# Paired row-product steps and an earlier TensorE warm-up in a convolution and two-expert-layer kernel

### Which function is being tuned?

```
out  = einsum('bshk,bskhg->bshg', softmax(weight_gen), 7-tap windows of x)   # causal, 8 heads
x    = out.reshape(14336, 192)
# layer 2: soft mixture, 8 experts x 4 slots
logits     = x @ phi                          # 32 columns
slot_input = softmax(logits, over tokens).T @ x
slot_out   = relu(slot_input @ w1[e]) @ w2[e]  # F = 1024
x          = softmax(logits, over slots) @ slot_out
# layer 3: one expert for each token
e_idx  = argmax(x @ w_gate, axis=1)
gate_w = softmax(x @ w_gate)[e_idx]
eom    = sigmoid(x @ w_output_gate)
out[t] = gate_w[t] * eom[t, e_idx[t]] * (relu(x[t] @ w1[e_idx[t]]) @ w2[e_idx[t]])
```

### What does the change do?

The row products are issued in pairs of steps: for each of the four groups, both steps' products follow each other before the next group's. The two hidden products that look ahead stand before the two products of the first group. The count at which the `rows_ps` semaphore stands after each step is redefined accordingly. ScalarE and VectorE empty the four PSUM banks behind the eviction of step 1 in place of partly ahead of it. Ten warm-up products in place of twelve are issued, before the waits for the first product and the constants in place of behind them.

```diff
--- before.py
+++ after.py
@@ -304,7 +304,13 @@
 
             if fc < 0:
                 return rows_count(blk - 1, fc + FC, s)
-            return blk * (FC - 1 + B) + (fc + 1 if fc < FC - 1 else FC + s)
+            if fc < FC - 2:
+                done = fc + 1
+            elif fc == FC - 2:
+                done = FC - 2 + B
+            else:
+                done = FC - 1 + s if s < B - 1 else FC - 1 + B
+            return blk * (FC - 1 + B) + done
 
 
         @block.sync
@@ -668,12 +674,10 @@
             def run_pass(n):
                 def step(b, par, first, last):
                     for fc in range(FC):
-                        if fc == 1 and not first:
-                            for s in range(B - 1):
-                                y_low(b - 1, 1 - par, n, s)
                         hi_half(b, fc, n)
                         if fc == 1 and not first:
-                            y_low(b - 1, 1 - par, n, B - 1)
+                            for s in range(B):
+                                y_low(b - 1, 1 - par, n, s)
                             y_high(1 - par)
                         if fc < 2 and first and isinstance(n, int):
                             w2_high(n, fc + 1)
@@ -820,11 +824,10 @@
                     nc.tensor.matmul(P_TOP, rep[:, :], neg_top[:, :], start=True, stop=True).then_inc(nt_ps, 1)
 
             pe.wait_ge(c_ready, 5)
+            keep_warm(10, p_logT)
             pe.wait_ge(rep_ready, 8)
             pe.wait_ge(ph_in, 64)
             pe.wait_ge(one_set, 1)
-            pe.wait_ge(tap, 1)
-            keep_warm(12, p_logT)
             chunk_loop(pe, step)
 
 
@@ -927,22 +930,26 @@
 
                 pe.wait_ge(ct_in[q % 2], FILL * (2 * n + q // 2 + 1))
 
-            def rows(b, par, fc, n, first):
+            def row_pair(b, par, fc, s, n, first):
+
                 i = (n * NBLK + b) * FC + fc
-                pe.wait_ge(lo_sb, i + 1)
-                for s in range(B):
-                    if first and fc == 0:
+                if s == 0:
+                    pe.wait_ge(lo_sb, i + 1)
+                    if first and fc % 2 == 0:
+                        pe.wait_ge(w2_lo[fc // 2], n + 1)
+                if fc == 0:
+                    if first:
                         pe.wait_ge(gs_lo, NG * n + s + 1)
-                    if fc == 0 and s < B - 1:
+                    if s < B - 1:
                         wait_for(pe, y_sb, (n * NBLK + b - 1) * B + s + 1)
-                    elif fc == 0:
+                    else:
                         wait_for(pe, yhi_sb, n * NBLK + b)
-                    nc.tensor.matmul(p_y[s][:, 0:2 * D], h_hi[:, fc % 4, s * P:(s + 1) * P], w2s[:, fc, :],
-                                     start=(fc == 0), stop=False)
-                    mm = nc.tensor.matmul(p_y[s][:, D:2 * D], h_lo[:, fc % 4, s * P:(s + 1) * P], w2s[:, fc, 0:D],
-                                          start=False, stop=(fc == FC - 1))
-                    if fc == FC - 1 or s == B - 1:
-                        mm.then_inc(rows_ps, 1)
+                nc.tensor.matmul(p_y[s][:, 0:2 * D], h_hi[:, fc % 4, s * P:(s + 1) * P], w2s[:, fc, :],
+                                 start=(fc == 0), stop=False)
+                mm = nc.tensor.matmul(p_y[s][:, D:2 * D], h_lo[:, fc % 4, s * P:(s + 1) * P], w2s[:, fc, 0:D],
+                                      start=False, stop=(fc == FC - 1))
+                if fc == FC - 1 or s == B - 1:
+                    mm.then_inc(rows_ps, 1)
 
             def run_pass(n):
                 wait_for(pe, y_sb, n * NBLK * B)
@@ -967,18 +974,22 @@
                 slot_weights(3)
 
                 def step(b, par, first, last, late=False, turn=False, quarter=0):
-                    for fc in range(FC):
-                        if first and fc % 2 == 0:
-                            pe.wait_ge(w2_lo[fc // 2], n + 1)
-                        if first and fc + 2 < FC:
-                            pe.wait_ge(gs_lo, NG * n + (fc + 2) // 2 + 1)
-                        if fc + 2 < FC:
-                            hidden(b, fc + 2, n, late)
+                    def ahead(fc):
+                        if fc < FC:
+                            if first:
+                                pe.wait_ge(gs_lo, NG * n + fc // 2 + 1)
+                            hidden(b, fc, n, late)
                         elif not last:
-                            if quarter and fc + 2 == FC:
+                            if quarter and fc == FC:
                                 filled(quarter, n)
-                            hidden(b + 1, fc + 2 - FC, n, late or turn)
-                        rows(b, par, fc, n, first)
+                            hidden(b + 1, fc - FC, n, late or turn)
+
+                    for fc in range(0, FC, 2):
+                        for s in range(B):
+                            for k in range(2):
+                                if s == 0:
+                                    ahead(fc + 2 + k)
+                                row_pair(b, par, fc + k, s, n, first)
 
                 step(0, 0, True, False)
                 step(1, 1, False, False, quarter=1)
@@ -1380,14 +1391,12 @@
                     if isinstance(n, int) and not first:
                         todo = gate_steps(b, par, n) + todo
                     for fc in range(FC):
-                        if fc == 1 and not first:
-                            for s in range(B - 1):
-                                y_row(b - 1, 1 - par, n, s)
                         lo_half(b, fc, n)
                         if fc < 2 and first and isinstance(n, int):
                             gs_low(n, fc + 2)
                         if fc == 1 and not first:
-                            y_row(b - 1, 1 - par, n, B - 1)
+                            for s in range(B):
+                                y_row(b - 1, 1 - par, n, s)
 
                         for _ in range(0 if fc < 2 else 3 if fc < 3 else 2):
                             if todo:
```

### Where does the old version spend its time?

The page is one execution under the profiler, slowest core; times in us unless marked ns, Lnnn a source line. Parts: engine busy times, 40 slices in busy tenths (PEclk is TensorE's granted clock), DMA queues, the critical chain, the costliest instruction groups (busy, mean ns, idle before and its releaser), DMA issues.

```text
span 549.5 us, 12632 instructions
## 1 busy us (share of the span) xinstructions
PE 526.1 (96%) x4064; PEld 475.2 (86%) x4064; DVE 440.3 (80%) x933; ACT 276.9 (50%) x645; POOL 154.1 (28%) x81
## 2 busy tenths in 40 slices
PE   2999999999999999999999999999999999999994
PEld 1889999899999568999998999988999999999994
DVE  6889999999999556677778777788777777777875
ACT  2143444444544644555565555565555565555652
POOL 5968888888782201200002000002000000000000
PEclk9999999999999999999999999999999999999998
DMA  8546557776320894420000700001700001000011
GB/s 254 175 160 191 177 182 220 240 208 196 117 102 1 265 216 116 109 85 30 29 29 29 191 29 29 29 29 45 177 29 29 29 29 58 29 29 29 30 58 34
DMA packets 36393, 55.46 MB, mean 101 GB/s; under 512 B 3212, under 2 KB 29068, under 8 KB 34696
## 3 DMA queue, kind: packets, MB, share of 16 engines
q1 hardware_dynamic: 36240, 54.76, 32.5%
q10 hardware_dynamic: 120, 0.28, 0.2%
HBM read 36.68 MB, written 11.01 MB: 87 GB/s over the span
## 4 chain that ended last, share of the span: by engine, by line
PE 87%; ACT 4%; DVE 3%; DMA 2%; issue 2%; ACTq 0%; SPq 0%; POOL 0%; DVEq 0%; POOLq 0%
PE bank L940 31%; PE bank L716 20%; PE bank L942 13%; PE bank L923 9%; PE bank L747 3%; PE bank L758 3%; PE bank L765 2%; ACT xcT L546 2%; ACT y_lo L656 2%; PE bank L784 1%; PE bank L859 1%; DVE y_all L1357 1%; PE bank L880 1%; DMA x_raw<-in_x 1%; DMA w2e<-in_moe_w 1%
## 5 line engine op out<-in xcount | busy, mean ns | idle before, releaser
L940 PE MATMUL bank<-w2s,h_hi 128*128 128x384 f32 x896 | 275.1, 361 | 1.4 <-DVE gs L1325 0.2
L942 PE MATMUL bank<-w2s,h_lo 128*128 128x192 f32 x896 | 224.4, 250 | 0.0
L1342 DVE SCALAR_TENSOR_TENSOR h_lo<-bank,h_hi 128x512 fp32r<-128x512 f32 x224 | 154.9, 692 | 42.5 <-ACT h_hi L666 35.1
L666 ACT ACTIVATE h_hi<-bank 128x512 fp32r<-128x512 f32 x224 | 135.5, 605 | 103.8 <-PE bank L923 103.8
L940 PEld LDWEIGHTS bank<-w2s,h_hi 128*128 128x128 f32 x896 | 168.7, 188 | 15.9 <-DVE y_all L1357 6.9
L942 PEld LDWEIGHTS bank<-w2s,h_lo 128*128 128x128 f32 x896 | 170.3, 190 | 8.2
L1060 DVE TENSOR_TENSOR prod<-x_raw,bank 128x1536 f32<-128x1536 f32 x70 | 119.8, 1745 | 1.4 <-DMA x_raw<-in_x 1.0
L716 PE MATMUL bank<-ident,prod 128*128 128x128 f32 x1020 | 118.6, 273 | 0.0
L716 PEld LDWEIGHTS bank<-ident,prod 128*128 128x128 f32 x1020 | 112.0, 140 | 5.5 <-issue 4.5
L923 PE MATMUL bank<-cT,gs 128*128 (+1 forms) x224 | 93.2, 417 | 1.5 <-DVE h_lo L1342 1.5
L450 POOL TENSOR_TENSOR prod<-x_raw,w_pool 128x1536 f32<-128x1536 f32 x28 | 79.3, 2833 | 27.0 <-DVE w_pool L1045 20.0
(11 more groups left out here) (130 smaller groups left out, 387.1 us busy)
## 6 DMA issues: line engine op xcount, KB each, us to landing
x_raw<-in_x SPq DMA_DIRECT2D x13, 1344.0 KB, 5.8
out<-y_all SPq DMA_DIRECT2D x27, 384.0 KB, 2.3
sw<-in_moe_w SPq DMA_DIRECT2D x8, 768.0 KB, 8.5
cT<-eT_hi SPq DMA_DIRECT2D x32, 112.0 KB, 2.3
cT<-eT_lo SPq DMA_DIRECT2D x32, 112.0 KB, 2.3
w_raw<-in_weight_gen SPq DMA_DIRECT2D x14, 224.0 KB, 7.9
sw2b<-in_moe_w SPq DMA_DIRECT2D x1, 3072.0 KB, 18.9
sw2a<-in_moe_w SPq DMA_DIRECT2D x2, 768.0 KB, 7.6
```

The source lines that it names most:

```text
L666: nc.scalar.activation(h_hi[:, fc % 4, :], p_h[fc % 2][:, :], ACT.Relu).then_inc(hi_sb, 1)
L940: nc.tensor.matmul(p_y[s][:, 0:2 * D], h_hi[:, fc % 4, s * P:(s + 1) * P], w2s[:, fc, :], start=(fc == 0), stop=False)
L942: mm = nc.tensor.matmul(p_y[s][:, D:2 * D], h_lo[:, fc % 4, s * P:(s + 1) * P], w2s[:, fc, 0:D], start=False, stop=(fc == FC - 1))
L1342: nc.vector.scalar_tensor_tensor(h_lo[:, fc % 4, :], p_h[fc % 2][:, :], 0.0, h_hi[:, fc % 4, :].bitcast(F32), ALU.max, ALU.subtract).then_ ...
```

### How long did it take before?

| what | before |
| --- | --- |
| time, median of 3 runs | 551.62 us (551.41 to 551.76) |
| the profiled execution: time, span | 551.34 us, 549.5 us |
| busy: TensorE, VectorE, ScalarE | 526.1, 440.3, 276.9 us |
| granted TensorE clock, mean | 0.996 |
| L940 and L942, row products: count, mean of one | 896 of 361 ns, 896 of 250 ns |
| L666 h_hi eviction (ScalarE), L1342 h_lo (VectorE), mean | 605 ns, 692 ns |
| L656 y_lo (ScalarE), L1357 y_all (VectorE), mean | 425 ns, 411 ns |
| 60 to 140 us: busy of TensorE, VectorE | 80.0, 79.0 of 80 us |

### What happened to the run time?

Change in run time: -1.0%.

The changed kernel takes 546.45 us (median of 4 runs, 546.34 to 546.89) against 551.51 us for the kernel before beside it: a ratio of 0.990, 95% interval 0.986 to 0.993, so 5.1 us by the medians. Told apart at 2%, that is "the same", to which the prediction gave a chance of 0.04.

What follows compares the result with a forecast made beforehand. The prediction took TensorE to bound the token blocks. From 551.6 us it subtracted 8 us for the paired rows and 4 us for the start, giving 539.6 us; it predicted 540 us, range 531 to 548.

Steps and rivals of the forecast that it cites:

- 8 us from the paired rows: In the token blocks: 12.7 us of boundary waits regained, less some 5 us of new waiting, leaves about 8 us.
- The start: Before the convolution stage: the 8 us warm-up moves into idle time; at most 5.6 us comes back, 4 us counted.
- The block boundary: At 27 block openings: the weight load waits 0.47 us for the old block's sums to leave PSUM, 12.7 us in all.
- About 0.2 us of new waiting per block, some 5 us: In each block: hidden products issued 0.5 us apart make evictions queue up behind each other and the gate steps.
- The other side: In 112 pairs: second step's h_lo late behind gate steps, 0.2 us each, 22 us lost, about 557 us; slower: chance 0.10.

### Why was the prediction wrong?

The main cause of the outcome: the gain of 5 us comes from the earlier warm-up, and the paired rows gave back everything that they saved. With the warm-up moved and nothing else, the kernel took 0.992 of the time before (4.3 us); with the pairs and no warm-up change it took 1.0003 of it (interval 0.9991 to 1.0015). Most of the pairs' gain went into waits behind VectorE's three small steps for the expert choice (gmax, gsh and gv, called gate steps here) between the evictions of steps 2 and 3. With VectorE's gate steps issued behind the second eviction of a pair, and ScalarE's two exponentials for them two steps later, the same kernel takes 533.5 us in place of 546.4 us.

The prediction was 540 us: 8 us from the paired rows and 4 us from the start. The measured time lies in its range, but near the upper end: the gain was 5.1 us where 11.6 us were forecast.

- **The start, 4 us: right.** The argument was that the warm-up of 8 us moves into idle time, and that only what VectorE waited for late logits, at most 5.6 us, could come back. That wait fell by 4.4 us to 1.2 us, the last slot sums start 4.7 us earlier, and with the warm-up moved alone the time fell by 4.3 us.
- **The block boundary, 12.7 us of waits: the mechanism was right, the size a little low.** It was read from the step that opens a block (1.83 against 1.36 us), and from the waits for y_all and y_hi. The 1.83 us are of a block right behind a GpSimd pass; in most other blocks of that trace this step takes 1.92 to 2.01 us, so that the exact agreement of the two sums was luck. With the pairs both waits are gone, and with the gate steps moved as well a block takes 11.02 us against 11.55 us. Over 28 blocks that is 14.8 us.
- **"About 0.2 us of new waiting per block, some 5 us": wrong, and this is the step that failed.** The mechanism was the right one: two evictions that queue up, with gate steps among them. Its size was not: the waits for h_lo are 13.9 us in all, so that they cancel the 12.7 us. Of these, 10.5 us fall on the hidden product of step 5, mostly 0.40 to 0.45 us in a block; it needs the PSUM bank that the evictions of step 3 free. The trace of before held the terms that the forecast did not add up. They are three gate steps in a row, 0.72 us from 302.17 to 302.89 us in the lines below the list, and h_lo with 0.69 us. Before, successive hidden products came at least 1.36 us apart; paired, these two come 0.52 us apart. Moving one of the three (gv, 0.19 us) behind the second eviction alone took the wait from 0.41 to 0.23 us and brought 5.7 us (540.8 us).
- **The other side, "h_lo late in every pair, 22 us": it came in one pair per block.** The other pairs have two gate steps or none between their evictions and none of them waits in an ordinary block.
- **GpSimd, 3.4 of the 13.9 us: not in the forecast at all.** Twice a GpSimd pass holds up one of VectorE's steps, and the load of a hidden product then waits 1.72 us. These two blocks are 3.3 us longer than two ordinary ones; in the kernel before the two with such a pass were 1.3 us longer.

VectorE's timeline in the kernel before, around these gate steps (start us, us, instruction):

```profile
301.56 0.69 DVE L1342 SCALAR_TENSOR_TENSOR h_lo<-bank,h_hi 128x512 fp32r<-128x512 f32 x1
302.17 0.18 DVE L1237 TENSOR_REDUCE gmax<-gl 128x4 f32 x1
302.47 0.19 DVE L1242 TENSOR_TENSOR gsh<-gl,gmax 128x32 f32<-128x32 f32 x1
302.70 0.19 DVE L1246 SCALAR_TENSOR_TENSOR gv<-gsh,rank 128x32 f32<-128x32 f32 x1
302.89 0.69 DVE L1342 SCALAR_TENSOR_TENSOR h_lo<-bank,h_hi 128x512 fp32r<-128x512 f32 x1
```

Block by block, the changed kernel brought an ordinary block from 11.55 to 11.48 us (mean of the 24 blocks other than the first, the last and the two with a GpSimd pass), some 1.5 us in all, and made the two blocks with a GpSimd pass 1.9 us longer.

Left open: the listed waits of the blocks fell by some 2 us in all, yet the stretch is 0.1 us longer; the traces do not say how these fit. That h_lo of step 2 is itself about 0.3 us late, because ScalarE empties the last row bank first, is read from the timelines and was not tried apart; with only two gate steps left between the evictions, this pair still waited 0.23 us where the other pairs with two did not wait. How much of the 12.9 us that moving all gate steps brought belongs to ScalarE's exponentials was not tried apart either; the single step, moved without them, brought 5.7 us.

### What carries over to other kernels?

When two units of work are issued close together to gain time at a boundary, the engine behind them gets its work in pairs too: whatever small steps stood between its two parts now stand on the path of the second. List what stands between them, add it up against the time until the second part is needed, and put it behind the pair; here that was worth 12.9 us. An idle time that is removed is worth what its consumer can use: look at which wait appears next, and try the parts of a change one by one, because a sum of +4 and 0 looks like a change that half worked.

### What did the runs show of the hardware?

**A GpSimd pass held up a step of VectorE.** After, in the middle of the blocks (timeline):

```profile
290.34 2.09 POOL L497 TENSOR_TENSOR eT_lo<-logit,eT_hi 128x896 fp32r<-128x896 f32 x1
290.56 1.93 DVE L1291 TENSOR_TENSOR ogs<-ohs,grd 128x32 f32 x1
...
292.41 0.68 DVE L1353 SCALAR_TENSOR_TENSOR h_lo<-bank,h_hi 128x512 fp32r<-128x512 f32 x1
...
293.14 0.19 PEld L926 LDWEIGHTS bank<-cT,gs 128*128 128x128 f32 x1 [1.72 <-DVE h_lo L1353]
```

A step of VectorE that takes 0.19 us elsewhere took 1.93 us, to the end of the GpSimd pass (292.43 us). It reads two operands from SBUF. The Trainium skill, page "SBUF — State Buffer", section "Who interferes with whom", says that a VectorE instruction with two SBUF inputs contends with a GpSimd instruction that reads SBUF, and that the one which issues second waits out the first; the trace agrees. In the kernel before, each such pass stretched another step to 1.68 us, and the two blocks were 0.6 and 0.7 us longer than an ordinary one, in place of 1.7 us each: with less slack behind it, the same pass cost more.

**TensorE's busy share told nothing.** It is 96% before and after, and 97% with the gate steps moved, at 551, 546 and 534 us. The Trainium skill, page "Perfetto Trace Analysis", section "Identifying the Most-Contended Engine", calls it no good measure of how close a kernel is to its limit and names the busy share of the weight loads beside it; here that was 86, 87 and 89%.

**The clock fell in the middle of two profiled executions.** The first three lines are of the kernel with the warm-up moved alone, the last two of the one with the pairs alone (the windows view: window, us, busy of PE, PEld, DVE, ACT and POOL, granted clock, DMA share, GB/s):

```profile
204.00:208.00 4.00, 4.00 (x38) 4.00 (x37) 2.54 (x9) 0.00 (x0) 0.00 (x0) 1.00 0.39 88
208.00:212.00 4.00, 3.06 (x13) 2.55 (x12) 0.69 (x2) 0.34 (x1) 0.00 (x0) 0.68 1.04 288
212.00:216.00 4.00, 4.00 (x11) 3.18 (x10) 2.10 (x4) 1.79 (x6) 0.88 (x1) 0.50 0.07 20
...
212.00:216.00 4.00, 3.24 (x15) 2.74 (x15) 0.70 (x2) 0.22 (x1) 0.00 (x0) 0.69 1.08 290
216.00:220.00 4.00, 4.00 (x11) 3.19 (x10) 2.11 (x4) 1.84 (x5) 0.75 (x1) 0.50 0.10 30
```

From full (2.4 GHz) the granted clock fell to 0.50 (1.2 GHz), after TensorE had waited for the expert weights, 0.94 us with the warm-up alone and 0.76 us with the pairs alone. The eight slot-weight products behind that wait took 3.75 us in both, and 1.97 us where the clock stayed full. With the warm-up alone the first row product came 3.0 us later than in the run with the gate steps moved as well and the rows unpaired, which waited 0.89 us at the same place and kept its clock. So the length of this wait alone does not decide it, and what does stays open. It is part of the spread of the runs: with the warm-up alone the mean clock was 0.990 in the run of 549.59 us and 0.997 in the one of 547.48 us, and three of the 13 runs of the kernel before beside it had 0.990 and took 554.7 to 555.0 us against a median of 551.9 us. It is not all of it: two runs with the warm-up alone, both at 0.995, took 547.56 and 549.36 us.
